# Second layer's up product of two token tiles by Strassen's scheme, g_ln folded into the down weights, centring on ScalarE

## The edit

Two token tiles are taken together. X (2 tiles x 512) and w2_in (512 x 1024) are each cut into 2x2 blocks, and the pair's hidden block comes from 7 products of such blocks in place of 8. The sums of blocks of X are made by DVE in place in X, those of w2_in in the raw weights, and each sum is split as before. The products go to four banks, three of them onto an earlier product; ACT copies three results to SBUF (`keep_q1`, `keep_q5`, `keep_v`), DVE adds the others to them, and the row maximum, the exponential and the product read the 128x1024 rows from SBUF (`h2`, one buffer). The centring goes to ACT, and g_ln is multiplied into the split w2_out. POOL no longer splits weights; ACT and DVE do it in steps NS-4 to NS-1 of the first layer.

Cut to its core (`...` marks what is left out):

```diff
@@ tensor @@
-            def up2(t, n, first):
...
+            def up2(i, q):
+                n = i % 2
+                if q == Q1:
+                    pe.wait_ge(xcv_done, 8 * (i + 1))
+                    if i == 0:
+                        pe.wait_ge(g_done, NS)
+                    else:
+                        pe.wait_ge(sv_done, i)
+                elif q == Q5 and i > 0:
+                    pe.wait_ge(c12_done, i)
+                elif q == Q7 and i > 0:
+                    pe.wait_ge(c21_done, i)
+                elif q == Q2 and i > 0:
+                    pe.wait_ge(c11_done, i)
+                elif q == Q3:
+                    pe.wait_ge(s5_done, i + 1)
+                elif q == Q6:
+                    pe.wait_ge(s1_done, i + 1)
+                elif q == Q4:
+                    pe.wait_ge(z_done, i + 1)
+                if i == 0:
+                    pe.wait_ge(w2v_done, W2_READY[q])
+                dst = bank[:, BANK_OF[q], :]
+                for c in range(2):
...
+                    nc.tensor.matmul(dst, x_hi, w2_hi[q][:, c, :], start=f, stop=False, skip_group_check=True)
+                    nc.tensor.matmul(dst, x_hi, w2_lo[q][:, c, :], start=False, stop=False, skip_group_check=True)
+                    last = nc.tensor.matmul(dst, x_lo, w2_hi[q][:, c, :], start=False, stop=l, skip_group_check=True)
+                last.then_inc(q_done, 1)
             def turn(t, n, first):
...
                     pe.wait_ge(lt_lo_done, t)
...
+            for q in range(7):
+                up2(0, q)
             down(NS - 1)
-            up2(1, 1, True)
+            for q in (Q1, Q5, Q7, Q2):
+                up2(1, q)
             turn(0, 0, True)
-            up2(2, 0, False)
+            for q in (Q3, Q6, Q4):
+                up2(1, q)
+            turn(1, 1, False)
             down2(0, 0, True)
-            turn(1, 1, False)
-            up2(3, 1, False)
-            turn(2, 0, False)
             down2(1, 1, True)
-            for i in range(2, NT // 2):
-                for n in range(2):
-                    t = i * 2 + n
-                    up2(t, n, False)
-                    turn(t - 1, 1 - n, False)
-                    down2(t - 2, n, False)
+            for i in range(2, NP2):
+                t = 2 * i - 2
+                up2(i, Q1)
+                up2(i, Q5)
+                turn(t, 0, False)
+                up2(i, Q7)
+                up2(i, Q2)
+                turn(t + 1, 1, False)
+                up2(i, Q3)
+                up2(i, Q6)
+                up2(i, Q4)
+                down2(t, 0, False)
+                if i < NP2 - 1:
+                    down2(t + 1, 1, False)
...
@@ scalar @@
+            w2_split(Q3, 3)
+            w2_split(Q6, 0)
+            w2_split(Q4, 2)
             nc.scalar.preload_act_table_set("natural_log_exp_and_others")
+            keep_q1(0)
+            keep_q5(0)
+            keep_acc(NB - 1)
+            xc_first(1)
             w2_part(0)
+            xc_second(1)
+            keep_v(0)
             w2_part(1)
             w2_part(2)
+            soft(0, 0)
             w2_part(3)
+            centre(0, 0)
+            soft(1, 1)
+            keep_q1(1)
+            keep_q5(1)
             variance(0, 0)
+            centre(1, 1)
+            variance(1, 1)
             lt_part(0, 0, True)
+            keep_v(1)
+            lt_part(1, 1, True)
+            xc_first(2)
+            soft(2, 0)
+            centre(2, 0)
+            soft(3, 1)
+            variance(2, 0)
+            xc_second(2)
+            centre(3, 1)
+            variance(3, 1)
+            for i in range(2, NP2):
+                t = 2 * i
+                keep_y(t - 4, 0, i == 2)
+                keep_y(t - 3, 1, i == 2)
+                keep_q1(i)
+                keep_q5(i)
+                if i < NP2 - 1:
+                    xc_first(i + 1)
+                lt_part(t - 2, 0)
+                lt_part(t - 1, 1)
+                if i < NP2 - 1:
+                    xc_second(i + 1)
+                keep_v(i)
+                soft(t, 0)
+                centre(t, 0)
+                soft(t + 1, 1)
+                variance(t, 0)
+                centre(t + 1, 1)
+                variance(t + 1, 1)
+            keep_y(NT - 4, 0)
+            lt_part(NT - 2, 0)
+            keep_y(NT - 3, 1)
             lt_part(NT - 1, 1)
...
@@ vector @@
+            def xc_first(i):                # 128x512, then 5 operations of 128x256
...
+                vec.tensor_tensor(x1[:, 2:4, :], x1[:, 0:2, :], x1[:, 2:4, :], ALU.add).then_inc(xcv_done, 1)
+                dve.wait_ge(xcv_done, at + 3)
+                vec.tensor_tensor(x1[:, 0:2, :], x0[:, 0:2, :], x1[:, 0:2, :], ALU.add).then_inc(xcv_done, 1)
+                dve.wait_ge(xcv_done, at + 4)
+                vec.tensor_tensor(x0[:, 0:2, :], x0[:, 0:2, :], x1[:, 2:4, :], ALU.add).then_inc(xcv_done, 1)
+                dve.wait_ge(xcv_done, at + 5)
+                vec.tensor_tensor(x0[:, 2:4, :], x0[:, 0:2, :], x0[:, 2:4, :], ALU.add).then_inc(xcv_done, 1)
+            def xc_second(i):               # 2 of 128x512
...
+            def take_z(i):
+                dve.wait_ge(s5_done, i + 1)
+                dve.wait_ge(q_done, 7 * i + Q7 + 1)
+                vec.tensor_tensor(h2[:, 1, HF:F2], bank[:, BANK_OF[Q7], :], h2[:, 1, HF:F2], ALU.subtract).then_inc(z_done, 1)
+            def take_c11(i):                # 1 of 128x512
...
+            def take_rest(i):               # 3 of 128x512
...
             g_part(NS - 1)
...
+            take_z(0)
+            take_c11(0)
+            keep_acc(NB - 1)
+            xc_first(1)
             w2_part(0)
+            xc_second(1)
+            take_rest(0)
+            row_max(0, 0)
+            row_max(1, 1)
             w2_part(1)
+            do_solu(0, 0)
             w2_part(2)
+            do_solu(1, 1)
             w2_part(3)
             finish_rstd(0, 0)
+            take_z(1)
+            take_c11(1)
             lt_part(0, 0)
             finish_rstd(1, 1)
+            take_rest(1)
+            lt_part(1, 1)
...
+            for i in range(2, NP2):
+                t = 2 * i
+                if i < NP2 - 1:
+                    xc_first(i + 1)
+                lt_part(t - 2, 0)
+                take_z(i)
+                take_c11(i)
+                lt_part(t - 1, 1)
+                if i < NP2 - 1:
+                    xc_second(i + 1)
+                take_rest(i)
+                row_max(t, 0)
+                row_max(t + 1, 1)
+                do_solu(t, 0)
+                do_solu(t + 1, 1)
+                finish_rstd(t, 0)
+                finish_rstd(t + 1, 1)
```

More of the change, by code:

```diff
@@ L61 @@
 ORDER = ([("in", 0)] + [x for n in range(U1 - 1) for x in (("in", n + 1), ("out", n))] + [("out", U1 - 1)]
-         + [("in2", n) for n in range(U2)] + [("out2", n) for n in range(U2)])
+         + [("out2", n) for n in range(U2)])
 UW = len(ORDER) - U2
+HF = F2 // 2
+NP2 = NT // 2
+Q1, Q5, Q7, Q2, Q3, Q6, Q4 = range(7)
+TOKENS_AT = [0, 6, 5, 1, 4, 3, 2]
+BANK_OF = [0, 1, 2, 3, 1, 0, 2]
+ONTO = [False, False, False, False, True, True, True]
 RMS_EPS = 1e-6
@@ L79, in build @@
         X = sb("X", [P, KC, T])
+        ra = ExitStack()
+        ot = [sb(f"ot{n}", [P, DM], F32, ra) for n in range(2)]
+        lnv1 = sb("lnv1", [P, F2], F32, ra)
+        ra.close()
         stage = [sb(f"stage{n}", [P, UNIT]) for n in range(2)]
         gn = sb("gn", [P, 1])
-        gl = sb("gl", [P, F2])
+        sqd = sb("sqd", [P, F2])
         rstd = sb("rstd", [P, 4])
@@ L85, in build @@
         ln_eps = sb("ln_eps", [P, 1])
+        ra = ExitStack()
+        xc_hi1 = sb("xc_hi1", [P, 7, 2, P], F32R, ra)
+        xc_lo1 = sb("xc_lo1", [P, 7, 2, P], F32R, ra)
+        ra.close()
         xs_hi = sb("xs_hi", [P, KC, TB], F32R)
         xs_lo = sb("xs_lo", [P, KC, TB], F32R)
-        xt_hi = [xs_hi[:, :, n * P:(n + 1) * P] for n in range(2)]
-        xt_lo = [xs_lo[:, :, n * P:(n + 1) * P] for n in range(2)]
         tiny = sb("tiny", [P, 2, 16])
@@ L126, in build @@
         ra = ExitStack()
-        w2in_hi = sb("w2in_hi", [P, KC * F2], F32R, ra)
+        w2_hi, w2_lo = [None] * 7, [None] * 7
+        for q in (Q1, Q5, Q6, Q4, Q7, Q2, Q3):
+            w2_hi[q] = sb(f"w2_hi{q}", [P, 2, HF], F32R, ra)
+            w2_lo[q] = sb(f"w2_lo{q}", [P, 2, HF], F32R, ra)
+        h2 = sb("h2", [P, 2, F2], F32, ra)
+        e3 = sb("e3", [P, F2], F32, ra)
+        solu = sb("solu", [P, F2], F32, ra)
+        lnv = [sb("lnv0", [P, F2], F32, ra), lnv1]
+        xc_hi = [sb("xc_hi0", [P, 7, 2, P], F32R, ra), xc_hi1]
+        xc_lo = [sb("xc_lo0", [P, 7, 2, P], F32R, ra), xc_lo1]
+        sb("lt_gap", [P, 512], F32, ra)
+        lt_hi = [sb(f"lt_hi{n}", [P, NC2, P], F32R, ra) for n in range(2)]
+        lt_lo = [sb(f"lt_lo{n}", [P, NC2, P], F32R, ra) for n in range(2)]
+        rb = ExitStack()
+        w2raw = sb("w2raw", [P, KC, F2], F32, rb)
+        rb.close()
         w2out_hi = sb("w2out_hi", [P, NC2 * DM], F32R, ra)
```

(173 more changed lines are left out.)

241 lines of the change are left out of this document (109 added, 132 removed).

## What the kernel has to compute

```python
# attention without softmax, RMS norm, then two feed-forward layers
# x: 2304 tokens x 512
def _moe_ref(x, w_in, w_out):                 # 512 -> 2048 -> 512, first layer
    h = x @ w_in
    g = h * np.tanh(softplus(h))
    return g @ w_out

def _moe2_ref(x, w_in, w_out, g_ln):          # 512 -> 1024 -> 512, second layer
    h = x @ w_in
    h_max = np.max(h, axis=-1, keepdims=True)
    e = np.exp(h - h_max)
    sm = e / (np.sum(e, axis=-1, keepdims=True) + 1e-09)
    solu = h * sm
    mu = np.mean(solu, axis=-1, keepdims=True)
    var = np.mean((solu - mu) ** 2, axis=-1, keepdims=True)
    ln = (solu - mu) / np.sqrt(var + 1e-06) * g_ln
    return ln @ w_out
```

## Where the time went without the edit

| what | value |
|---|---|
| time, median of 3 (lowest, highest) | 668.98 us (667.99, 669.3) |
| the profiled execution: time, span | 668.91 us, 667.1 us |
| PE busy | 655.2 us (98%) |
| DVE, ACT, POOL busy | 248.3, 241.6, 16.4 us |
| chain that ended last, share of PE | 94% |
| granted clock, mean | 0.999 of full speed |
| `ot` write, one tile (ACT, 128x512) | 0.69 us |
| load of `stage`, 512 KB, issue to landing | 3.6 us |

### One profiled run, no edit

How to read it: one execution, slowest core, us unless ns; L and a number is a source line. 1 busy time by engine, 2 the same in 40 slices (tenths; PEclk the granted TensorE clock), 3 DMA queues, 4 the chain that set the end, 5 groups by cost and what they waited for, 6 DMA issues and landing times.

```text
span 667.1 us, 8560 instructions
## 1 busy us (share of the span) xinstructions
PE 655.2 (98%) x3480; PEld 552.2 (83%) x3480; DVE 248.3 (37%) x488; ACT 241.6 (36%) x439; POOL 16.4 (2%) x17
## 2 busy tenths in 40 slices
PE   6999999999999999999999999999999999999998
PEld 5887888888888899888888888888788888888886
DVE  0797333241111311411114113127764645546452
ACT  1687444322222322322222222245553544435342
POOL 0000000000000000000000008000000000000000
PEclk9999999999999999999999999999999999999999
DMA  8952323200000000000000003101000000000001
GB/s 335 421 227 72 118 95 95 63 1 0 1 0 1 1 1 1 2 0 1 0 1 0 1 1 126 32 0 64 17 16 32 17 31 17 31 18 17 31 17 47
DMA packets 9397, 32.58 MB, mean 49 GB/s; under 512 B 1168, under 2 KB 1296, under 8 KB 8848
## 3 DMA queue, kind: packets, MB, share of 16 engines
q1 hardware_dynamic: 9360, 32.05, 13.3%
HBM read 27.33 MB, written 4.72 MB: 48 GB/s over the span
## 4 chain that ended last, share of the span: by engine, by line
PE 94%; DVE 3%; DMA 1%; issue 0%; ACT 0%; SPq 0%; DVEq 0%
PE bank L288 25%; PE bank L289 24%; PE bank L290 24%; PE bank L416 4%; PE bank L415 4%; PE bank L414 4%; PE bank L319 2%; PE bank L429 2%; PE bank L305 2%; DMA qs<-qt 1%; PE bank L329 1%; DVE xs_lo L673 0%; DVE solu L781 0%; DVE w2out_lo L822 0%; SPq L228 0%
## 5 line engine op out<-in xcount | busy, mean ns | idle before, releaser
L726 DVE TENSOR_TENSOR g_lo<-gb,g_hi 128x512 fp32r<-128x512 f32 (+1 forms) x80 | 54.5, 681 | 274.3 <-ACT g_hi L508 274.3
L501 ACT ACTIVATE gb<-bank 128x512 f32<-128x512 f32 (+1 forms) x80 | 44.4, 555 | 272.0 <-PE bank L290 272.0
L288 PE MATMUL bank<-xs_hi,win_hi 128*128 128x512 f32 (+1 forms) x320 | 118.5, 370 | 0.2
L288 PE MATMUL bank<-g_hi,wout_hi 128*128 128x512 f32 (+1 forms) x320 | 117.8, 368 | 0.0
L290 PE MATMUL bank<-xs_hi,win_lo 128*128 128x512 f32 (+1 forms) x320 | 117.8, 368 | 0.0
L289 PE MATMUL bank<-xs_lo,win_hi 128*128 128x512 f32 (+1 forms) x320 | 117.8, 368 | 0.0
L290 PE MATMUL bank<-g_hi,wout_lo 128*128 128x512 f32 (+1 forms) x320 | 117.7, 368 | 0.0
L289 PE MATMUL bank<-g_lo,wout_hi 128*128 128x512 f32 (+1 forms) x320 | 117.7, 368 | 0.0
L288 PEld LDWEIGHTS bank<-xs_hi,win_hi 128*128 128x128 f32 x320 | 60.3, 188 | 11.5 <-DVE xs_lo L673 1.5
L288 PEld LDWEIGHTS bank<-g_hi,wout_hi 128*128 128x128 f32 x320 | 60.4, 189 | 10.3 <-issue 0.3
L290 PEld LDWEIGHTS bank<-g_hi,wout_lo 128*128 128x128 f32 x320 | 60.3, 189 | 10.1
(11 more groups left out here) (69 smaller groups left out, 657.9 us busy)
## 6 DMA issues: line engine op xcount, KB each, us to landing
stage<-w_in SPq DMA_DIRECT2D x12, 512.0 KB, 3.6
stage<-w_out SPq DMA_DIRECT2D x12, 512.0 KB, 3.6
kvt<-kv_pairs SPq DMA_DIRECT2D x8, 640.0 KB, 11.0
qs<-qt SPq DMA_DIRECT2D x4, 1152.0 KB, 9.1
out<-ot SPq DMA_DIRECT2D x18, 256.0 KB, 2.0
kvt<-kv_pairs SPq DMA_DIRECT2D x8, 512.0 KB, 11.8
gl<-g_ln SPq DMA_DIRECT2D x1, 512.0 KB, 4.9
ident<-ident_in SPq DMA_DIRECT2D x1, 64.0 KB, 9.9
```

Of the source, the lines that this page charges most:

```text
L288: nc.tensor.matmul(dst, w_hi, x_hi, start=start, stop=False)
L501: nc.scalar.activation(gb[s % 2][:, 0:n], h_ps[s % 4][:, 0:n], ACT.Mish).then_inc(g_done, 1)
L726: vec.tensor_tensor(g_lo[s % 2][:, 0:n], gb[s % 2][:, 0:n], g_hi[s % 2][:, 0:n], ALU.subtract).then_inc(glo_done, 1)
```

## Timing with the edit

The kernel now needs 6.2% more time.

The changed kernel takes 709.87 us (median of 4, 708.85 to 711.1) against 668.49 us before (median of 4): 6.2% slower, ratio 1.0618 (95% interval 1.0606 to 1.0631), or 41.4 us.

The account below looks back on a forecast made before the run. It took PE to bound the second layer before, and ACT and DVE to become one serial loop per pair after the change. 669 plus 12 (loop), 20 (start) and 2 (tail) gave about 702 us, range 688 to 712.

Parts of the forecast that it names:

- What PE saves: Second layer: 42 matmuls for 48 in a pair, 1.36 us less, 12.2 us over 9 pairs.
- The loop: Second layer's pairs: ACT and DVE become one serial loop, 25.4 us against 23.5 before, 12 us over 6 pairs.
- The sum: Whole kernel: 669 us, plus 12 for six pairs, 20 for the second layer's start, 2 for the tail: about 702.
- The start: Second layer's start: PE waits for operands, first centring and product copies; less the matmuls saved, about 20 us.
- The end: Kernel's tail: serial copies add 2 us.
- The case for the other side (658 us): Second layer: ACT and DVE lead enough to hide the waits, PE keeps its pitch, 658 us; chance of faster 0.08.

## Looking back

### Why the prediction was right, and where its sizes were off

The prediction was 702 us, range 688 to 712, slower at 0.90. The measured 709.87 us lies inside, 8 us above its centre.

- **What PE saves.** It said that 54 matmuls at 0.227 us, 12.2 us, are saved. PE executes 54 instructions fewer, and at full clock they start 0.23 us apart. Right.
- **Main cause: the order in which ACT and DVE do their work, each strictly in the order of the program, so that PE waits for them.** PE lost 25.6 us at the start of the second layer, 22.1 us in the six pairs of the loop and 5.8 us at the end. The same instructions in another order in all three places took 679.1 us instead of 709.9.
- **The loop.** It said that ACT and DVE become one serial loop per pair, 25.4 us long. The pairs that pause 2.8 us and keep the full clock take 25.2 us, and the mean is 25.86 against 23.54 for two tiles before. With nothing but the order of ACT's and DVE's calls changed in the loop (X's preparation behind the turned tile and into the idle time between the exponentials), the pair fell to 22.70 us and the kernel from 709.9 to 693.1 us, with DVE and ACT as busy as before (16.3 and 14.6 us a pair). That step was right, and the cause is shown to be order, not load. The Trainium skill, in PSUM — Partial Sum Buffer, Engine vs sequencer instructions, states that the queues of ScalarE and VectorE are strictly first in, first out; the trace agrees: the turned tile's low part waited behind 2.8 us of other work that it did not need.
- **The step that was missed: the clock.** The sum priced PE at 0.227 us a matmul everywhere, and no term was for a slower PE. After eight of its eleven pauses PE ran at half clock (0.50 of the full one from 467.8 to 471.8 us, which is the 1.2 GHz level), with 0.43 us between matmuls. In the loop this made three of six pairs 1.6 to 1.8 us longer; in one of them the rows show why: DVE waited 1.9 us instead of 0.35 for a product of PE. With ten matmuls whose result is overwritten put into each pair's pause and no other edit, the kernel took 707.2 us and the six pairs 150.8 instead of 155.2 us: 4.3 us of the loop. At the start the pauses add up to 17.65 us of 25.6 us lost; most of the other 8 us is the half clock by the distances of the matmuls, which no run isolated. The Trainium skill, in TensorE: Matmul & The Clock Gate, section "Wait — 56ns, not 53.3ns?", gives starts 426.7 ns apart at 1.2 GHz and 215.7 ns at 2.4 GHz for 512 columns; the trace has 427 ns for the first and 227 ns for the second, and the measured 227 ns is used here.
- **The sum, term by term.** The six pairs of the loop were priced at 12 us and took 13.9 us more than six times two tiles before (155.2 against 141.2). With the pauses filled, and so without the half clock, they took 9.6 us more, so that this part of the sum came out close is in part luck. The start was priced at 20 us and took some 23 (25.6 us lost less 2.7 us saved), the end at 2 us and took some 4 (5.8 us lost less 1.4 saved). Together that is the 8 us by which the prediction was low. The terms as written (669, 12, 20 and 2) also add up to 703, not 702.
- **The start.** It said pauses of 7.5 us before the second pair's products, 5.5 before the first transposes, 3.3 for the copies of that pair's products, some 4 for its sums and the first turned tile, and 5.7 before the third pair. Measured were 7.6, 4.1, 2.1, none and 3.9: as the rows read, PE at half clock came later and so waited less, while losing the time in the matmuls. Making the second pair's operands ahead of the copy of the first layer's last sums took 6.0 us off alone (703.9 us), and the first pause vanished. The chain was named rightly, but how it splits was off. One link of it is in the trace as said: right ahead of the first centring, ACT waited 4.3 us for the load of the fourth part of w2_out, and with the whole start reordered it waited for no load. The predicted pauses add up to 26 us, of which only "about 20 us" went into the sum. It took the matmuls saved off there, though two pairs save only 2.7 us, so this term was some 3 us too small by its own parts.
- **The end.** It said 2 us for copies that ACT makes one after the other. The pause before the last transposes is 3.9 us, and with the half clock 5.8 us are lost.
- **The case for the other side (658 us).** It asked that DVE's idle time before the row maxima, 63 us in the kernel before, be a reserve. DVE is idle in the changed kernel too (8.7 us in the pair of 25.20 us), but in the wrong place: the work that could fill this time stands in the program behind a wait, and DVE takes its work in order. In the reordered loop DVE does part of X's preparation between the two exponentials.
- **Centring and g_ln.** The prediction gave them no price. Made alone they took 668.03 us against 668.66 us: no loss.

What stays open: with the loop, the start and the end reordered the kernel took 679.1 us, so 30.7 of the 41.4 us are shown to be the order of the work, together with the half clock that its pauses brought. That kernel is still 22 us above the 656.8 us that PE's saving alone would give. Its pauses name the places (11.7 us up to and in the first pair of the loop, 2.1 us at the end), but whether further moves or more buffers close them was not tried.

### What to carry to other kernels

Engines that are far from full can still set the pace; here DVE and ACT were busy for 41% of the kernel, and for 16.5 and 14.5 us of a pair of 25.2 us. Write down each in-order queue as a list, add up one round of the loop through all queues, and compare that with the busiest engine's work. A scheme that saves matmuls and adds many small operations on other engines should have these placed where those engines wait, a pair ahead if the buffers allow, before it is judged; here the same instructions took 709.9 us in one order and 679.1 us in another, and 668.5 us without the scheme. And a pause of TensorE costs more than its length when the clock falls behind it.

### What was not expected of the hardware

The same pause did not always have the same price. Windows of the changed kernel, right behind two pauses of 2.78 us each in the same place of the loop (window and its length, then busy us of PE, PEld, DVE, ACT, POOL with counts, granted clock, DMA share, GB/s; the granted clock is 0.63, then 1.00):

```profile
566.40:570.60 4.20, 4.17 (x16) 3.44 (x17) 3.52 (x6) 2.12 (x4) 0.00 (x0) 0.63 0.01 4
...
593.20:597.40 4.20, 4.19 (x23) 3.60 (x24) 3.52 (x6) 2.44 (x5) 0.00 (x0) 1.00 0.02 4
```

Behind the first, PE did 16 matmuls in 4.2 us, behind the second 23, with nothing different in the program. Of the five pauses of 2.8 to 3.0 us before a pair's second transposes in the loop, three were followed by the half clock. Before a pause of 1.79 us and after it the clock stayed at 1.00.
